# Low parts of the second product's weights: negated high parts from ScalarE and an adding transfer on GpSimd's queue

### Which function is being tuned?

```python
# 1. causal convolution over 7 taps; the taps of each of 8 heads are a softmax of its weights
w = np.exp(weight - weight.max(-1, keepdims=True)); w = w / (w.sum(-1, keepdims=True) + 1e-9)
out = np.einsum('hk,bskhg->bshg', w, x_unf)          # x is (2, 4096, 192), float32
x = out.reshape(8192, 192)
# 2. first feed-forward layer, SiLU
h = x @ w_in; x = (h * (1 / (1 + np.exp(-h)))) @ w_out      # w_in (192, 2048), w_out (2048, 192)
# 3. second layer, ELU
h = x @ w_in2; g = np.where(h > 0, h, np.exp(np.minimum(h, 0)) - 1); return g @ w_out2
```

### What was edited?

The subtraction that made the low parts of w_out on VectorE goes (`low_out`, 16 pieces, two instructions each). In its place:

- ScalarE writes the negated high parts into the low part's columns: `negate_hi`, two Copy instructions with scale -1.0 through an fp32r output, from the staged piece. For the pieces 0 and 1 they come before the first period, for the others in period q (layer 1) or in the period of the split (layer 2), after the split.
- GpSimd issues two transfers a piece that read w_out again from the chip's memory and add it to what is there (rows of 128 and of 64 floats). They wait for the negation, and have one semaphore for each of four slots, `s_wol[q % 4]`.
- `gate_ready` waits for these semaphores in place of VectorE's.
- A staging buffer is free after the negation. SyncE's reload order is sorted by the split's period + 0.2 in place of the period of `low_out`.

```diff
+            for q in range(NPIECE):                              # GpSimd
+                l, j = divmod(q, NPAIR)
+                wt = wo[l][:, 2 * j:2 * j + 2, :]
+                w_rows = [w_out_1, w_out_2][l][j * PW:(j + 1) * PW, :].rearrange("(t p) d -> p t d", p=P)
+                done = s_wol[q % NSTG]
+                if q >= NSTG:
+                    eng.wait_ge(done, 32 * (q // NSTG))
+                eng.wait_ge(s_neg, 2 * q + 2)
+                eng.dma_start(wt[:, :, D + REST:2 * D], w_rows[:, :, 0:P], accum_op=ALU.add).then_inc(done, 16)
+                eng.dma_start(wt[:, :, D:D + REST], w_rows[:, :, P:D], accum_op=ALU.add).then_inc(done, 16)
...
+            def negate_hi(q):                                    # ScalarE
+                l, j = divmod(q, NPAIR)
+                wt = wo[l][:, 2 * j:2 * j + 2, :]
+                eng.activation(wt[:, :, D + REST:2 * D], stg_out(q)[:, :, 0:P], ACT.Copy, scale=-1.0).then_inc(s_neg, 1)
+                eng.activation(wt[:, :, D:D + REST], stg_out(q)[:, :, P:D], ACT.Copy, scale=-1.0).then_inc(s_neg, 1)
...
             split_hi(2)
+            negate_hi(0)
             conv_hi_b(0, 0)
             conv_hi_b(0, 1)
             split_hi(3)
+            negate_hi(1)
...
-                for q in range(NSTG, NPIECE):
-                    if piece_period(q) == u:
+                for q in range(2, NPIECE):
+                    if q >= NSTG and piece_period(q) == u:
                         split_hi(q)
+                    if u == (q if q < NPAIR else piece_period(q)):
+                        negate_hi(q)
...
-            def low_out(q):                                      # VectorE
-                eng.wait_ge(s_whi, 2 * q + 2)
-                eng.tensor_tensor(wt[:, :, D + REST:2 * D], stg_out(q)[:, :, 0:P],
-                                  wt[:, :, 0:P].bitcast(F32), ALU.subtract).then_inc(s_wol, 1)
-                eng.tensor_tensor(wt[:, :, D:D + REST], stg_out(q)[:, :, P:D],
-                                  wt[:, :, P:D].bitcast(F32), ALU.subtract).then_inc(s_wol, 1)
...
-                    eng.wait_ge(s_wol, 2 * (q - NSTG + 1))       # SyncE, load_piece
+                    eng.wait_ge(s_neg, 2 * (q - NSTG + 1))
...
-            todo += [(-8 + q if q < NSTG else max(piece_out_period(q - NSTG), -1), 1, load_piece, q)
+            todo += [(-8 + q if q < NSTG else max(piece_period(q - NSTG), -1) + 0.2, 1, load_piece, q)
...
                 if c == 0:                                       # TensorE, gate_ready
-                    eng.wait_ge(s_wol, 2 * (l * NPAIR + j + 1))
+                    q = l * NPAIR + j
+                    eng.wait_ge(s_wol[q % NSTG], 32 * (q // NSTG + 1))
```

More of the change, by code:

```diff
@@ L91, in piece_period @@
         return q - 2 if q < NPAIR else SPLIT2[q - NPAIR]
-    def piece_out_period(q):
-        return q if q < NPAIR else SPLIT2[q - NPAIR]
     ROWS0, ROWS = 4, 5
@@ L174, in mixed_two_layer_ffn @@
         s_wir = sem("s_wir")
-        s_wol = sem("s_wol")
+        s_neg = sem("s_neg")
+        s_wol = [sem(f"s_wol{i}") for i in range(NSTG)]
         s_tapin = sem("s_tapin")
@@ L405, in low_in_rest @@
                                       wi[l][rows, j, cols].bitcast(F32), ALU.subtract).then_inc(s_wir, 1)
-            def low_out(q):
-                l, j = divmod(q, NPAIR)
-                wt = wo[l][:, 2 * j:2 * j + 2, :]
-                eng.wait_ge(s_whi, 2 * q + 2)
-                eng.tensor_tensor(wt[:, :, D + REST:2 * D], stg_out(q)[:, :, 0:P],
-                                  wt[:, :, 0:P].bitcast(F32), ALU.subtract).then_inc(s_wol, 1)
-                eng.tensor_tensor(wt[:, :, D:D + REST], stg_out(q)[:, :, P:D],
-                                  wt[:, :, P:D].bitcast(F32), ALU.subtract).then_inc(s_wol, 1)
             for k in range(NTAP):
@@ L437, in _ @@
                 low_in_rest(q)
-            low_out(0)
             eng.wait_ge(s_fn, 1)
@@ L468, in take_first @@
                     eng.wait_ge(s_whi, 2 * NPIECE)
-                    eng.wait_ge(s_wol, 2 * NPIECE)
+                    eng.wait_ge(s_neg, 2 * NPIECE)
+                    eng.wait_ge(s_wim, NPIECE)
+                    eng.wait_ge(s_wir, 2 * NPIECE)
                 eng.tensor_copy(res, acc[s % 2][:, 0, :]).then_inc(s_first2, 1)
@@ L507, in _ @@
                         gate_low(u)
-                for q in range(1, NPIECE):
+                for q in range(3, NPIECE):
                     if q == 3 and u == 0 or q > NSTG and piece_period(q) == u:
@@ L511, in _ @@
                         low_in_rest(q)
-                    if piece_out_period(q) == u:
-                        low_out(q)
                 for s in range(NSTAGE):
```

### Where does the old version spend its time?

One profiled execution on the slowest core, in us unless ns is written; L12 is line 12 of the kernel. 1 busy time (PEld: TensorE's weight loads), 2 busy tenths in 40 slices (PEclk: granted clock), 3 DMA queues, 4 the chain that ended last, 5 costly groups with the idle time before them and its releaser, 6 DMA issues.

```text
span 1127.1 us, 22724 instructions
## 1 busy us (share of the span) xinstructions
PE 1116.6 (99%) x9728; PEld 1096.0 (97%) x9728; DVE 779.4 (69%) x951; ACT 640.4 (57%) x732; POOL 0.3 (0%) x5
## 2 busy tenths in 40 slices
PE   8999999999999999999999999999999999999998
PEld 6788999999999999999999999999999999999997
DVE  7876568888755636888875653787886654377776
ACT  6566665546556656545555565555456565555553
POOL 0000000000000000000000000000000000000000
PEclk9999999999999999999999999999999999999999
DMA  4311100001000000000100000000010000000000
GB/s 141 113 32 32 34 1 1 15 15 29 11 20 15 15 1 1 3 14 15 30 15 15 15 16 1 1 15 2 15 29 29 1 1 1 1 1 15 15 1 28
DMA packets 17394, 21.48 MB, mean 19 GB/s; under 512 B 1936, under 2 KB 12176, under 8 KB 17296
## 3 DMA queue, kind: packets, MB, share of 16 engines
q1 hardware_dynamic: 17152, 20.03, 6.3%
q10 hardware_dynamic: 144, 0.01, 0.0%
HBM read 13.74 MB, written 6.29 MB: 18 GB/s over the span
## 4 chain that ended last, share of the span: by engine, by line
PE 97%; DVE 2%; issue 1%; ACT 0%; DVEq 0%
PE acc L613 50%; PE hid L597 45%; PE acc L711 1%; DVE glo L453 0%; PE acc L703 0%; DVE mixa L365 0%; PE acc L706 0%; DVE mixb L365 0%; DVE wi L404 0%; ACT g L328 0%; PE acc L597 0%; DVE wo L411 0%; DVE wi L397 0%; PE acc L705 0%; ACT x L271 0%
## 5 line engine op out<-in xcount | busy, mean ns | idle before, releaser
L597 PE MATMUL hid<-x,wi 64*128 64x512 f32 x4335 | 689.4, 387 | 0.4
L597 PEld LDWEIGHTS hid<-x,wi 64*128 64x128 f32 x4335 | 557.7, 184 | 8.5 <-PE acc L597 1.8
L613 PE MATMUL acc<-ghi,wo 64*128 64x512 f32 x3036 | 539.8, 386 | 1.0 <-DVE ghi L440 1.0
L453 DVE TENSOR_TENSOR glo<-g,ghi 128x1024 fp32r<-128x1024 f32 x256 | 313.7, 1225 | 321.1 <-ACT g L328 180.7
L613 PE MATMUL acc<-glo,wo 64*128 64x512 f32 x2024 | 425.7, 386 | 3.7 <-issue 3.5
L613 PEld LDWEIGHTS acc<-ghi,wo 64*128 64x128 f32 x3036 | 413.2, 184 | 4.9 <-issue 1.4
L613 PEld LDWEIGHTS acc<-glo,wo 64*128 64x128 f32 x2024 | 299.5, 184 | 7.6 <-issue 4.7
L328 ACT ACTIVATE g<-hid 128x1024 f32<-128x1024 f32 x255 | 261.3, 1025 | 28.5 <-PE hid L597 28.4
L296 ACT ACTIVATE ghi<-g 128x1024 fp32r<-128x1024 f32 x128 | 135.8, 1061 | 231.8 <-DVE g L461 231.8
L324 ACT ACTIVATE ghi<-hid 128x1024 fp32r<-128x1024 f32 x126 | 129.6, 1029 | 206.2 <-PE hid L597 206.2
L461 DVE SCALAR_TENSOR_TENSOR g<-hid,g 128x1024 f32<-128x1024 f32 x128 | 156.7, 1225 | 4.4
(11 more groups left out here) (56 smaller groups left out, 227.3 us busy)
## 6 DMA issues: line engine op xcount, KB each, us to landing
xa<-x_rows SPq DMA_DIRECT2D x16, 259.0 KB, 3.0
stg<-w_in SPq DMA_DIRECT2D x16, 256.0 KB, 3.1
outT<-stg SPq DMA_DIRECT2D x16, 256.0 KB, 2.0
stg<-w_out SPq DMA_DIRECT2D x16, 192.0 KB, 3.2
xb<-x_rows SPq DMA_DIRECT2D x32, 65.5 KB, 2.8
outT<-tail SPq DMA_DIRECT2D x16, 128.0 KB, 2.3
tap<-tap_rows ACTq DMA_DIRECT2D x1, 7.0 KB, 3.3
```

The lines of the kernel that those rows point to most:

```text
L453: eng.tensor_tensor(glo[:, u % NG, :], g[:, u % 2, :], ghi[:, u % NG, :].bitcast(F32), ALU.subtract).then_inc(s_glo, 1)
L597: return eng.matmul(hidden_part(u, t), wt, mv, start=t == home and n == 0, stop=t == home and n == 4 if u < LAG else t != home and n == 3)
L613: return eng.matmul(acc[s % 2][:, bank, :], wt[rows, 2 * j + t, cols], mv, start=leads and j == 0 and n == 0, stop=not leads and j == NPAI ...
```

### How fast was the old version?

| | |
|---|---|
| median of 3 runs | 1130.4 us (1130.34 to 1130.42) |
| profiled execution, whole | 1128.95 us |
| its span in the trace | 1127.1 us |
| TensorE matmuls busy | 1116.6 us, 99% |
| TensorE weight loads busy | 1096.0 us, 97% |
| VectorE busy | 779.4 us, 69%, 951 instructions |
| ScalarE busy | 640.4 us, 57%, 732 instructions |
| GpSimd busy | 0.3 us |
| granted clock of TensorE | 0.9 or more of full speed in each of 40 slices |

### Faster or slower?

About level: a run takes 0.14% less time than it did.

The changed kernel takes 1127.74 us at the median of 20 executions (1126.87 to 1129.86), beside 1130.22 us (1128.66 to 1130.42) for the kernel before on the same chips. The ratio of all executions is 0.9986 with a 95% interval of 0.9979 to 0.9992; the two medians alone would give 0.9978, and the last point on the prediction says why they flatter the change. So it is faster by 0.14%, clear of zero, but less than the 0.2% that I had set as the bound of "faster". The forecast 1126.7 us lies a microsecond too low; the range 1126.0 to 1135.0 holds the time.

A forecast was written before the change was run, and what follows sets the result against it. TensorE's matmuls fill 99% of the 1127.1 us span, so only three early stalls behind VectorE could be won. Gains of 3.7 us, all else hidden, gave a span of 1123.4, or 1126.7 us on the median's scale; range 1126.0 to 1135.0.

The forecast's parts named there:

- The three stalls: TensorE's delays at periods 8, 16 and 24: 2.95, 1.01 and 0.93 us, 4.9 us in all that could be won.
- hid: hid(u): time when TensorE has finished the hidden values of period u, read from ScalarE's timeline; undisturbed it advances 4.307 us.
- The gain of 2.6 at period 8: VectorE without four subtraction pairs ends L389 at 43.95 instead of 46.57; hid(8) at 47.8 instead of 50.41 us.
- the 0.54 twice: Periods 16 and 24: one VectorE subtraction pair ahead of L389 goes each time, gaining 0.54 us each.
- Sum 3.7: VectorE's relief over periods 8, 16 and 24: 2.6 + 0.54 + 0.54 us.
- The pair of copies: ScalarE's negation, two copies a piece, about 0.55 us together after overlap; costs nothing, up to 0.3 us at period 8.
- The price of the transfers: L, from negation to landing of GpSimd's pair: taken as 4.8 us, bounds 3.8 and 8, so hidden by 0.3 us.
- The allowance: Time from negation until TensorE asks for the weights: 5.1 us for pieces 3 to 5, 5.3 for piece 2.
- SyncE's part: Buffers free at the negation, so loads 5 and 6 go earlier, x(2) and x(3) behind loads 5 and 11: no gain alone.
- the rival of somewhat late transfers: GpSimd's adding transfers take L between 5.1 and 7 us; at 6, 1128.2 us. Chance 0.27.
- VectorE and GpSimd in each other's way: Rival: fast one-input VectorE instructions held during transfer preparation; first second product up to 2 us late, 1128.7 us. Chance 0.07.
- my own formula for the loss: Late transfers delay TensorE repeatedly: loss 2 (L - 5.1), and from L = 6.1 also L - 6.1; first 0.35 us free.

The follow-up runs named there:

- plain transfers: Changed kernel with plain transfers on GpSimd's queue in place of the adding ones, leaving out the addition: one execution of 1125.83 us.
- without transfers: Changed kernel without any adding transfer, TensorE waiting for the negation instead: one execution of 1124.93 us.
- the hybrid: Changed kernel with negation and adding transfers only for pieces 2 to 6, 8 and 10, VectorE subtracting for the others, SyncE's old order: 1126.98 us, ratio 0.9976.
- four transfers: Kernel before with adding transfers only for pieces 2 to 5, and VectorE's work on pieces 6, 8 and 10 moved behind the convolution's last low part: 1125.75 us.
- two holds: Changed kernel with SyncE holding piece 5's load and x(2) for piece 1's transfers, piece 11's load and x(3) for piece 7's: 1125.98 us, ratio 0.9967.
- the filler: Kernel before with five more matmuls where TensorE stands idle ahead of the first second product: 1130.26 us, ratio 1.0001.
- three moves: Kernel before with VectorE's subtraction put elsewhere for pieces 6, 8 and 10, no transfers: 1126.96 us, ratio 0.9976.
- all moves: Kernel before, no transfers; piece 6's subtraction and all VectorE work on pieces 8 and 10 moved behind the convolution's last low part: 1126.26 us, ratio 0.9972.

### Why was the prediction right, and where it was not?

- **Where the time is.** The three stalls at the first periods of chunks 1, 2 and 3 were where I had read them. The rule that hid comes 3.84 us after the last L389 held at 3.84 to 3.88 wherever that instruction was what TensorE waited for; with plain transfers hid(8) came after 3.98, held up by transfer 4. The gain of 2.6 at period 8 was 2.35 in the changed kernel and 2.6 without transfers (21.93 beside 24.49 from hid(3) on); the 0.54 twice was 0.66 and 0.58. Sum 3.7, by the steps 3.8 without transfers and 3.6 with them. The span without transfers is 4.0 shorter, but 0.2 of that lie ahead of hid(3), where the other kernels without an early transfer are as early as this one.
- **ScalarE.** The pair of copies took 0.42 and 0.31 us (expected 0.43 and 0.33), and ScalarE never became the bound.
- **The price of the transfers was too low.** I took 4.8 us from negation to landing. Measured for piece 3: negation done at 28.40, first transfer started at 28.70, second at 29.43, landed 4.6 us later, 5.6 us in all; 5.4 to 5.9 for the pieces 2 to 6. Left out was the time from the negation to GpSimd's start, 0.30 us for the pieces 0 to 3 and 0.55 from piece 4 on, where GpSimd has a second wait ahead of the transfer (the slot's semaphore). The adding, 0.8 to 1.1, was met by my 1.0.
- **The allowance was too small, by a misreading.** I had 5.1 us, with the negation behind the split. ScalarE's loop goes up in q, so in period u the negation of piece u comes ahead of the split of piece u + 2: L275 at 27.79, L269 at 28.29. That makes 8.61 - 2.44 = 6.2 us. A third error goes the other way: TensorE does not ask for the weights when hid(v+2) is done but 0.4 us earlier. Its weight loads stood idle for piece 7 from 51.90, hid(9) is 52.36; and in the steps that a transfer made late, the landing less the loss lies 0.33 to 0.41 us ahead of hid(v+2). So the allowance is 5.8 us for piece 3 and its like, and piece 4's transfer, at 5.9, is the one that the weight loads waited 0.2 us for. That the pieces 2 to 6 were hidden otherwise, as forecast, is luck, since errors in the price and in the allowance cancel; by these numbers and with the order that I had in mind, the pieces 2 to 5 would have been late by 0.5 to 1.2 us each.
- **SyncE's part, "worth nothing alone", is the step that failed.** I costed the moved loads by when their data is wanted and never asked what runs beside them. The bunch behind piece 11 made transfer 7 take 6.2 us, 7.5 from the negation (46.11 to 53.58 us), and cost 1.60 us. That is the rival of somewhat late transfers, at another place and from another cause than I gave: not an L that is long everywhere, but one that is long where loads stand beside it. The loads suffer in turn, as piece 5's did in the hybrid and with four transfers. With two holds, transfers 1 and 7 both went down to 4 us. The Trainium skill says as much ("DMA: Bandwidth & Descriptors", Issuing engines are not separate DMA queues): transfers started by ScalarE, SyncE or GpSimd run on the same 16 engines and interleave. The trace agrees, with a DMA share of 1.09 in the 3 us before the stall. Had I read that rule against the moved loads, a loss was to be expected; its size I could not have had from it.
- **VectorE and GpSimd in each other's way** was priced at up to 2 us and is 0.16 (CAST 0.85 against 0.69). The Trainium skill ("SBUF — State Buffer", Who interferes with whom) says that a VectorE instruction in a two-port mode and GpSimd block each other fully, for the whole of the instruction that came first. Here a CAST that began 0.37 us after GpSimd's second issue, with 1.34 us of that issue to go, was lengthened by 0.16 us only; beside the plain transfer's issue, with 0.33 us to go, it was lengthened by 0.16 us too. Whether the CAST runs in such a mode no row shows.
- **Slips in the sums.** By my own formula for the loss, 3L - 16.3 from L = 6.1 on, the gain is used up at L = 6.8 and not at 6.9, and 30.14 / 7 is 4.306. Neither moves the forecast.
- **The size of the gain.** At the full clock, 1128.7 to 1127.7 is 1.0 us in the larger bunch of executions (10 of 14) and 1.8 in the smaller one (4 of 14), where the forecast was 3.7; at the lower clock it is 1.6 (1130.3 to 1128.7). The one execution with a trace, 1126.91 us, is of the smaller bunch, so the steps above account for that bunch and not for the 0.8 us more of the larger one. A transfer that lands later would fit, but it is not shown. The medians of 20 differ by 2.5 us because 11 of 20 executions of the kernel before stand at its upper level (1130.2 or more), and only 6 of 20 of the changed kernel have the clock's fall (mean clock 0.998). No part of the sum foresaw that, and it brings the median nearer to the forecast: luck too.

### What carries over to other kernels?

When TensorE is busy 99% of the time, use the rows of the engine that waits for it as a ruler, find the few steps that are too long, and move work behind the instruction that each step waits for before you hand it to another engine: that alone gave 2.4 us at the full clock (1126.26 beside 1128.7), where the change gave 1.0 to 1.8. A transfer that an engine waits for must be costed together with the loads that run beside it, and a change of an issue order is also a change of what it runs beside. Its deadline is when the waiting engine first stands idle for it, here 0.4 us ahead of what the ruler says. If executions of one kernel differ by more than what you look for, sort them by the granted clock before you read a median.

### What did the runs show of the hardware?

- An adding transfer of 64 KB on GpSimd's queue lands 3.5 us after its start when nothing runs beside it, a plain one 2.8. GpSimd itself is busy 1.71 us with the adding one and 0.72 with the plain one. It starts 0.30 us after the negation that it waits for, and 0.55 us after it where a second wait stands ahead of the transfer, in every trace.
- Beside four to seven issues of SyncE, the same transfer took 5.2 to 7.4 us, beside the two of one piece 3.9 to 5.7. The delay is mutual: the load of piece 5's w_out (192 KB) landed after 3.2 us without a transfer beside it, and after 4.3 and 4.4 us beside that of piece 2.
- A VectorE CAST (128x1024) beside GpSimd's issue of a transfer took 0.85 us instead of 0.69.
- In two traces the granted clock of TensorE fell to 0.50 for some 3 us, from about 22 us on. By the mean clock, it does so in about 6 of 10 executions of the kernel before (12 of 21 beside the filler), and it costs 1.6 us. Filling the 1.4 us in which TensorE stands idle ahead of it changed nothing (6 of 10). It was rarer in other kernels: 6 of 20 in the changed one, none in ten executions of the hybrid and of the one with three moves, and one of ten with all moves, though none of the edits of these three acts before 23 us. What brings it down, and why these kernels are spared, stays open.
